# Unused TensorE products before and between the tiles of the second router

**Profile.** The page is one execution under the profiler, slowest core; times in us unless marked ns, Lnnn a source line. Parts: engine busy times, 40 slices in busy tenths (PEclk is TensorE's granted clock), DMA queues, the critical chain, the costliest instruction groups (busy, mean ns, idle before and its releaser), DMA issues.

```text
span 969.5 us, 16554 instructions
## 1 busy us (share of the span) xinstructions
PE 865.0 (89%) x4679; PEld 729.3 (75%) x4680; DVE 548.5 (57%) x910; ACT 364.4 (38%) x610; POOL 556.4 (57%) x360
## 2 busy tenths in 40 slices
PE   4899999999981999999999999999593959999994
PEld 3688888888871788788878787877493748888883
DVE  5888888889856444444444444444255345545541
ACT  3778787777853312222022111101421103443110
POOL 7575757566406988556155334227532757898472
PEclk9999999999995899999999999999855879999997
DMA  7635353344976666545245324237362735576432
GB/s 163 165 101 127 87 155 102 99 115 124 418 293 229 213 250 227 190 151 177 82 151 171 129 97 146 87 125 226 124 229 66 167 138 196 200 234 213 132 115 80
DMA packets 78209, 157.36 MB, mean 162 GB/s; under 512 B 27876, under 2 KB 28644, under 8 KB 75494
## 3 DMA queue, kind: packets, MB, share of 16 engines
q1 hardware_dynamic: 44742, 67.86, 22.8%
q10 hardware_dynamic: 26624, 67.12, 21.9%
q0 software_dynamic: 6816, 22.04, 6.7%
HBM read 107.66 MB, written 49.33 MB: 162 GB/s over the span
## 4 chain that ended last, share of the span: by engine, by line
PE 60%; issue 13%; POOL 12%; DMA 6%; DVE 5%; ACT 2%; SPq 1%; ACTq 0%; POOLq 0%; DVEq 0%
PE banks L1402 10%; PE banks L1404 10%; PE banks L1403 10%; POOL arena L779 8%; PE banks L1249 5%; PE banks L1267 4%; DMA tokens_and_shared<-rows_by_slot 3%; PE banks L1268 3%; PE banks L1240 3%; PE banks L1241 3%; PE banks L1217 2%; PE banks L1417 2%; PE banks L1340 2%; PE banks L1279 2%; PE banks L1393 2%
## 5 line engine op out<-in xcount | busy, mean ns | idle before, releaser
L779 POOL TENSOR_TENSOR arena<-raw_ring,arena 128x1024 fp32r<-128x1024 f32 x128 | 302.2, 2397 | 207.6 <-ACT arena L949 207.1
L949 ACT ACTIVATE arena<-raw_ring 128x1024 fp32r<-128x1024 f32 x128 | 133.4, 1058 | 448.2 <-PE banks L1404 259.2
L1402 PE MATMUL banks<-arena,split_h 128*128 x352 | 144.8, 411 | 14.3 <-DVE split_h L527 10.5
L1402 PE MATMUL banks<-arena,split_x 128*128 x352 | 143.3, 407 | 5.3 <-DVE split_x L494 5.3
L1404 PE MATMUL banks<-arena,split_h 128*128 x352 | 140.0, 398 | 0.0
L1404 PE MATMUL banks<-arena,split_x 128*128 x352 | 139.9, 397 | 0.0
L1403 PE MATMUL banks<-arena,split_h 128*128 x352 | 139.8, 397 | 0.0
L1403 PE MATMUL banks<-arena,split_x 128*128 x352 | 139.7, 397 | 0.0
L500 DVE TENSOR_SCALAR tokens_and_shared<-banks 128x512 f32<-128x512 f32 x88 | 60.7, 691 | 104.6 <-PE banks L1404 104.5
L1091 DVE TENSOR_TENSOR arena<-banks,arena 128x384 fp32r<-128x384 f32 x192 | 99.0, 542 | 19.7 <-ACT arena L877 19.7
L1085 DVE TENSOR_REDUCE top<-banks 128x1 f32<-128x768 f32 x96 | 91.0, 948 | 21.4 <-PE banks L1241 20.7
(11 more groups left out here) (198 smaller groups left out, 1412.2 us busy)
## 6 DMA issues: line engine op xcount, KB each, us to landing
raw_ring<-in_moe_w ACTq DMA_DIRECT2D x128, 512.0 KB, 4.0
tokens_and_shared<-rows_by_slot SPq DMA_DIRECT2D x37, 256.0 KB, 3.6
rows_by_slot<-arena SPq DMA_DIRECT2D x8, 1024.0 KB
raw_ring<-in_q SPq DMA_DIRECT2D x40, 192.0 KB, 3.6
raw_ring<-in_k SPq DMA_DIRECT2D x40, 192.0 KB, 4.0
results_by_slot<-tokens_and_shared SPq DMA_DIRECT2D x29, 256.0 KB, 3.5
rows_by_slot<-arena SPq DMA_DIRECT2D x5, 1028.0 KB
results_by_slot<-arena SPq DMA_DIRECT2D x5, 1024.0 KB
```

The source lines that it names most:

```text
L779: gp.tensor_tensor(arena[:, lo:lo + PIECE], ring[:, slot * PIECE:(slot + 1) * PIECE], arena[:, hi:hi + PIECE].bitcast(F32), ALU.subtract). ...
L949: act.activation(arena[:, hi:hi + PIECE], ring[:, slot * PIECE:(slot + 1) * PIECE], ACT.Copy).then_inc(w_high, 1)
L1402: pe.matmul(out_ap, left[:, 0, tile], hi, start=(b == 0), stop=False)
```

**Timings so far.**

| What | us |
| --- | --- |
| Time, median of 3 runs | 965.67 (964.83 to 965.71) |
| The profiled execution's own time | 971.52 |
| Its span in the profile | 969.5 |
| TensorE busy | 865.0 (89% of the span) |
| VectorE busy | 548.5 (57%) |
| ScalarE busy | 364.4 (38%) |
| GpSimd busy | 556.4 (57%) |

**Computes.**

```python
def _moe_ref(x, w_gate, w_noise, noise, w1, w2):
    ...
    for e in range(E):
        for k in range(2):
            mask = top2[:, k] == e
            h = np.maximum(x[mask] @ w1[e], 0.0)
            out[mask] += top2_w[mask, k, None] * (h @ w2[e])
    return out.astype(np.float32)

def _moe2_ref(x, w_gate, w1, w2, capacity):
    N, D = x.shape                      # 1536, 512
    logits = x @ w_gate                 # 8 experts
    expert_idx = np.argmax(logits, axis=1)
    ...
    h = np.maximum(np.einsum('ecd,edf->ecf', disp, w1), 0.0)
    y = np.einsum('ecf,efd->ecd', h, w2)
    ...
    return out

def reference(**kwargs):
    attn_out = _attn_ref(**attn_kwargs)
    x = np.ascontiguousarray(attn_out.transpose(0, 2, 1, 3)).reshape(B * S, H * D)
    x = _moe_ref(x=x, **moe_kwargs)
    return _moe2_ref(x=x, **moe2_kwargs)
```

**Change tried.** A helper issues products of the bf16 identity with the 256 first bf16 columns of the identity's memory into PSUM bank 4. Nothing reads their results. There are 56 of them in layer 1 ahead of the first tile's transposes, behind the last product of layer 0, and four behind the logits that are issued in each of the tiles 1 to 11, so 44 more. They wait for nothing and signal nothing.

```diff
@@ -1342,6 +1342,13 @@
                                            stop=(b == DB - 1 and part == 1))
                     mm.then_inc(z.logits, 1)
 
+                def keep_going(count):
+
+                    for _ in range(count):
+                        pe.matmul(bank(4, 2 * P), ident_b[:, :], ident[:, :].bitcast(BF16), start=True, stop=True)
+
+                if s == 1:
+                    keep_going(56)
                 for t in range(NT if s == 1 else 0):
                     pe.wait_ge(combined, t + 1)
                     need(pe, z.x_low, t - 1)
@@ -1351,6 +1358,7 @@
                     mm.then_inc(z.x_turn, 1)
                     if t:
                         logits(t - 1)
+                        keep_going(4)
                 if s == 1:
                     logits(NT - 1)
                 pe.wait_ge(z.mask_ready, 1)
```

**After the run.** The kernel now needs 0.71% more time.

The changed kernel takes 974.23 us (median of 22 runs, 969.38 to 978.94), the kernel before 966.62 us on the same chip (22 runs, 963.62 to 972.26). The ratio is 1.0071, with a 95% interval of 1.0054 to 1.0088: slower by 0.7%.

What follows compares the result with a forecast made beforehand. The prediction took TensorE's chain at half clock to bound the combining stage. Eleven tiles gaining 0.68 us each give 7.5 us, less about 1 us for slow early tiles: 959 us, range 955 to 975.5 us.

Steps and rivals of the forecast that it cites:

- TensorE sets the pace of this stage: In the combining stage, the chain runs through TensorE alone in a steady tile, 2.48 us a tile for twelve tiles.
- a gain or a loss here reaches the end one for one: Routing, gathers, scatters and second expert layer wait for the combining stage's end, so any change there should reach the kernel's end.
- The 56 did fit in the pause: Ahead of tile 0, the 56 products take about 6.4 us of TensorE's idle pause of about eight and delay nothing.
- The prices: Per combining tile at full clock: transposes 0.55 us, router products 0.78, fillers 0.46, some 1.8 us instead of 2.48.
- the sum gave: Over the combining stage, eleven tiles times 0.68 us gain 7.5 us; slow early tiles take about 1 us back.
- The other side: Clock falls again at the first combining tiles; 44 fillers at 0.21 us add 9.3 us, 975 us; slower had chance 0.27.
- The step that failed: The 56 keep the clock up until shortly before tile 0; eleven combining tiles then each gain 0.68 us at full clock.
- the gathers set the pace of the first four tiles: At the start of the combining stage, gathers pace four tiles; they should barely fit under some 1.8 us a tile.

**Why the prediction was wrong.**

The prediction forecast 959 us and gave a faster kernel a chance of 0.68; measured were 974.23 us against 966.62.

**The main cause.** In most executions TensorE's clock is lost between the end of the 56 unused products and the dense part of the combining stage, and the 44 unused products between the tiles then run at half clock on the chain that sets the end. (For the 22 timed runs this is read from their mean clocks, 0.935 to 0.944; two executions with 0.953 and 0.957 took 962.76 and 955.67 us.) In the trace of an execution that lost it the clock fell some 3.5 us after the last of the 56; a tile took 3.25 us (0.85 transposes, 1.51 router products, 0.89 unused products) instead of 2.48 before. From the last copy of the first expert layer to the sum of the logits it took 46.40 us against 38.52, 7.9 us more, while all that comes behind took the same 235 us. The measured loss is 7.6 us between the medians. With the 44 products alone, and none ahead, the kernel took 971.32 us against 962.99 (ratio 1.0092); with the 56 alone 963.21 against 962.99 (0.9991). The loss is that of the 44, and the 56 did not pay for it. In the trace with the 56 alone the same stretch took 37.25 us, 1.3 us less than before.

**What was right.** That TensorE sets the pace of this stage, and that a gain or a loss here reaches the end one for one. The 56 did fit in the pause and delayed nothing. The prices were close: at full clock 0.44 us for transposes, 0.79 for router products and 0.47 for the four unused ones, 1.70 us a tile, where 1.8 was forecast (0.55, 0.78, 0.46). Where the clock held, the stage was 8.3 us shorter than before (30.23 against 38.52), more than the 6.5 us that the sum gave, the transposes being cheaper than forecast. The other side was named too, with nearly its price: the clock falls at the first tiles and the 44 cost 9.3 us, 975 us in all. They cost 0.77 us a tile (3.25 against 2.48), not the full 0.89 us of four products, because the transposes behind them took 0.85 us in place of 0.97. Over eleven tiles that is 8.5 us; 7.6 us showed in the time.

**The step that failed.** The prediction took it to be enough that the 56 keep the clock up until shortly before tile 0, and then counted eleven tiles at full clock. The runs showed a second pause in between: the first tiles wait for their gathers, so TensorE had two groups of transposes, about 1.3 us of work, in the 3.5 us behind the 56, and the clock fell to 0.50 there. Two facts in the trace of before spoke against the step. The first is that the gathers set the pace of the first four tiles, which the prediction itself said. The second is that the stage's own work did not bring the clock back: TensorE was busy without a break from 710 to 730 us at 0.50, so busy time alone was no ground to count on the full clock. The chance of 0.68 for the gain rested on no row of the profile.

The evidence is the kernel with most of that second pause filled: 66 products ahead in place of 56 and six behind the transposes of tile 0. It took 959.95 us against 967.58 (ratio 0.9912, 0.9880 to 0.9944, with two of its ten runs, 969.68 and 975.14 us, left out), and its traced execution had a clock of 1.00 throughout the stage. With the same beginning but without the 44 it was back at 966.43 against 967.58 (0.9977): the clock held for three tiles and fell in the next pause. So the gain was there to be had in most executions, with sixteen more products of about 0.11 us. What stays open: the change with its 56 was not run beside these two kernels, on their chip, and why most of its executions lose the clock and some keep it is not shown.

**The misleading trace.** The profiled execution of the change showed the clock held through a like sparse 3.5 us and took 962.76 us, quicker than all 22 timed runs. Two more executions of the same kernel took 972.66 and 955.67 us. The same instructions with nearly the same pauses can go either way: TensorE waited 1.42 and 0.68 us for the first two tiles where the clock was kept, 1.45 and 0.86 us where it was lost. The Trainium skill (TensorE: Matmul & The Clock Gate, section What's actually happening) says that the activity window is free-running and that the place of the change of clock therefore varies between runs of a kernel. The traces agree in that the same program kept the clock once and lost it once; that the phase of such a window decides it is not shown by any run here.

**What to carry to other kernels.**

Unused products that are to hold TensorE's clock should cover the thin stretches up to the dense work, above all the first tiles that wait for data. Here one that was left open (3.5 us with 1.3 us of work) made the rest of them a pure cost in most executions, at the half-clock price of 0.22 us instead of 0.12 for 256 columns. Ask of each such product what it costs if the clock is down anyway: here the 56 ahead of the stage, in a pause, cost nothing that could be measured (0.9991), and the 44 between the tiles, on the critical chain, 0.9% (1.0092). And where the clock can go two ways, compare the mean granted clock of the profiled execution with that of the timed ones before reading its trace as the typical one.

**What the runs showed of the hardware that was not expected.**

- A clock that was down was not raised by the stage's steady but thin work. With four 128-column transposes, eight 16-column products and four 256-column products in every 3.25 us, TensorE was busy 4.00 of 4.00 us and stayed at 0.50 for more than 30 us. The same mix begun at full clock kept it at 1.00, in two traces. So with this mix the stage stayed at the level at which its dense part began. At the start of the second expert layer, in the trace of before, dense 512-column products raised the clock after 5.7 us (751.7 to 757.4 us). The Trainium skill (TensorE: Matmul & The Clock Gate, section What's actually happening) has activity release the throttle; by the profile's busy time this stage doesn't agree.
- The clock outlasted pauses by some microseconds. With nothing at all on TensorE from 695.3 us it fell at about 699.3 us before the change, 4.0 us later; with the 44 products alone, 2.9 us after the last product of the first expert layer. With two thin groups in between it fell 3.5 us (whole change) and 4.4 us (the 56 alone) behind the last unused product, and once, with nearly the same pattern, not at all. In the kernel with the filled beginning and no products between the later tiles it fell 4.2 us behind the last unused product, although transposes and router products kept TensorE busy for 3.4 us of that.
